# Adding epsilon to the softmax row sums: a tensor_scalar in place of a tensor_reduce over pairs

## The edit

`row_sum` had two places per row, the sum and a constant 1e-9 written once at the start, and epsilon was added by a reduction over the two. Now `row_sum` has one place per row, and an immediate 1e-9 is added by a tensor_scalar. The memset, its semaphore and its wait are gone. `row_sum` is half as large, 48 bytes per partition in place of 96.

```diff
-        row_sum = sb("row_sum", [P, CHUNKS_PER_PAIR, CHUNK_TILES, 2], F32)
+        row_sum = sb("row_sum", [P, CHUNKS_PER_PAIR, CHUNK_TILES], F32)
...
-        eps_known = sem("eps_known")
...
                 nc.scalar.activation(probs[z][:, :], score_bank(z), ACT.Exp, bias=neg_max[:, z:z + 1],
-                                     accum_out=row_sum[:, c, j, 0:1]).then_inc(exp_done, 1)
+                                     accum_out=row_sum[:, c, j:j + 1]).then_inc(exp_done, 1)
...
-            nc.vector.memset(row_sum[:, :, :, 1], 1e-9).then_inc(eps_known, 1)
-            v_.wait_ge(eps_known, 1)
...
-                nc.vector.tensor_reduce(row_eps[:, c, :], row_sum[:, c, :, :], AX, ALU.add).then_inc(eps_done, 1)
+                nc.vector.tensor_scalar(row_eps[:, c, :], row_sum[:, c, :], 1e-9, None, ALU.add).then_inc(eps_done, 1)
```

## What the kernel has to compute

```python
# attention over hash buckets: 2 batches x 8 heads, 768 tokens, head size 64
scores = scale * np.matmul(q, k.transpose(0, 1, 3, 2))
scores = np.where(mask, scores, -1000000000.0)
scores = scores - np.max(scores, axis=-1, keepdims=True)
attn = np.exp(scores)
attn = attn / (np.sum(attn, axis=-1, keepdims=True) + 1e-09)
return np.matmul(attn, v).astype(np.float32)
...
# then a dense layer pair: g = s * relu(x @ w_in)**2 + b; g @ w_out  (1536 x 512, inner 2048)
# then a mixture of 8 experts, each token to its best one (512 -> 1024 -> 512)
```

## Baseline

| what | before |
|---|---|
| median of 3 runs | 748.38 us (748.04 to 750.34) |
| profiled execution | 748.38 us, span 746.6 us |
| PE / DVE / ACT / POOL busy | 94% / 57% / 43% / 35% of the span |
| busy from 60 to 260 us: PE / DVE / ACT / POOL | 199.48 / 187.25 / 162.18 / 144.66 us |
| L838, the epsilon | x32, 148 to 150 ns each, 49.3 to 264.1 us |
| L842, the inverse | x32, 164 to 171 ns each |

### One profiled run, no edit

How to read it: one execution, slowest core, us unless ns; L and a number is a source line. 1 busy time by engine, 2 the same in 40 slices (tenths; PEclk the granted TensorE clock), 3 DMA queues, 4 the chain that set the end, 5 groups by cost and what they waited for, 6 DMA issues and landing times.

```text
span 746.6 us, 12026 instructions
## 1 busy us (share of the span) xinstructions
PE 703.5 (94%) x3809; PEld 591.6 (79%) x3809; DVE 423.2 (57%) x795; ACT 321.9 (43%) x634; POOL 264.5 (35%) x269
## 2 busy tenths in 40 slices
PE   5889999999999999999999999999964999999995
PEld 2469999999999887888888888888863788778884
DVE  0399999999999855458345645643346411331110
ACT  0078878878878842222211222221414322442221
POOL 1646777677677740035006203500001112112121
PEclk9999999999999999999999999999986999999998
DMA  9822311321341110003001100010117611101010
GB/s 277 259 64 56 106 53 53 99 59 53 95 121 56 57 57 1 0 2 113 0 1 56 56 0 0 1 58 0 57 59 252 254 57 36 50 29 58 28 58 33
DMA packets 22348, 50.80 MB, mean 68 GB/s; under 512 B 3136, under 2 KB 5312, under 8 KB 22304
## 3 DMA queue, kind: packets, MB, share of 16 engines
q1 hardware_dynamic: 19008, 42.34, 18.1%
q0 software_dynamic: 2320, 7.34, 3.0%
q10 hardware_dynamic: 976, 0.56, 0.4%
HBM read 43.95 MB, written 6.55 MB: 68 GB/s over the span
## 4 chain that ended last, share of the span: by engine, by line
PE 87%; DVE 4%; DMA 4%; SPq 2%; issue 1%; ACT 1%; ACTq 0%; POOL 0%; POOLq 0%; DVEq 0%
PE ps L1191 9%; PE ps L1210 8%; PE ps L1355 6%; PE ps L1356 6%; PE ps L1357 6%; PE ps L1337 6%; PE ps L1338 6%; PE ps L1339 6%; PE ps L1224 5%; PE ps L1225 4%; PE ps L1466 3%; PE ps L1468 3%; PE ps L1467 3%; PE ps L1426 3%; PE ps L1428 3%; PE ps L1427 3%
## 5 line engine op out<-in xcount | busy, mean ns | idle before, releaser
L677 ACT ACTIVATE relu<-ps 128x512 f32<-128x512 f32 x48 | 28.7, 598 | 190.6 <-PE ps L1339 190.6
L833 DVE TENSOR_TENSOR pt_lo<-ps,pt_hi 128x384 fp32r<-128x384 f32 x192 | 100.2, 552 | 10.2 <-ACT pt_hi L624 6.3
L624 ACT ACTIVATE pt_hi<-ps 128x384 fp32r<-128x384 f32 x192 | 87.8, 498 | 40.6 <-PE ps L1210 25.5
L613 ACT ACTIVATE probs<-ps,neg_max 128x768 f32<-128x768 f32 x96 | 87.2, 908 | 30.6 <-DVE neg_max L824 30.4
L1210 PE MATMUL ps<-cst,probs 128*128 128x128 f32 x576 | 90.3, 274 | 1.1 <-DVE pt_lo L833 1.0
L824 DVE TENSOR_REDUCE neg_max<-ps 128x1 f32<-128x768 f32 x96 | 90.9, 948 | 0.0
L1355 PE MATMUL ps<-wo_hi,g_hi 128*128 128x512 f32 x192 | 76.1, 396 | 0.6 <-DVE xt_lo L901 0.6
L1356 PE MATMUL ps<-wo_lo,g_hi 128*128 128x512 f32 x192 | 75.5, 393 | 0.0
L1357 PE MATMUL ps<-wo_hi,g_lo 128*128 128x512 f32 x192 | 75.3, 392 | 0.0
L1337 PE MATMUL ps<-xt_hi,wi_hi 128*128 128x512 f32 x192 | 75.1, 391 | 0.0
L1210 PEld LDWEIGHTS ps<-cst,probs 128*128 128x128 f32 x576 | 70.0, 144 | 6.3 <-DVE pt_lo L833 2.1
(11 more groups left out here) (156 smaller groups left out, 1505.6 us busy)
## 6 DMA issues: line engine op xcount, KB each, us to landing
w_raw<-w SPq DMA_DIRECT2D x16, 512.0 KB, 6.3
raw_k<-kT SPq DMA_DIRECT2D x32, 192.0 KB, 3.4
raw_q<-qT SPq DMA_DIRECT2D x32, 192.0 KB, 3.7
wi_raw<-w_in SPq DMA_DIRECT2D x4, 1024.0 KB, 5.0
wo_raw<-w_out SPq DMA_DIRECT2D x4, 1024.0 KB, 5.3
pair_raw<-qT SPq DMA_DIRECT2D x8, 384.0 KB, 8.9
pair_raw<-kT SPq DMA_DIRECT2D x8, 384.0 KB, 14.9
raw_v<-v SPq DMA_DIRECT2D x16, 192.0 KB, 2.4
```

Source lines behind the costliest of these rows:

```text
L833: nc.vector.tensor_tensor(pt_lo[c % 2][sl], unit(tt, h).rearrange("p (k q) -> p k q", k=3), pt_hi[c % 2][sl].bitcast(F32), ALU.subtract).t ...
```

## Forecast, written ahead of the run

TensorE was taken to bound the attention stage, VectorE close behind. Holds of 2.1 us a pair less 1.1 us of room, over seven pairs, plus 1 to 2 us for the last, gave 9 us: from about 748.3 to 757 us (751 to 764).

## Measured

The edit cost 1.0% of the run time.

The change made the kernel slower: 757.11 us (755.89 to 757.7, 4 runs) against 749.21 us (748.04 to 750.34, 4 runs), a ratio of 1.0103 with a 95% interval of 1.008 to 1.0128. The profiled execution took 757.69 us, with a span of 755.9 us where it was 746.6 us.

A forecast was written before the change was run, and what follows sets the result against it.

The forecast's parts named there:

- That the path set by TensorE has VectorE close behind it: Attention stage, 60 to 260 us: TensorE bounds it, busy 199.5 of 200 us, with VectorE close behind at 187.3 us.
- That the instruction's own size and the missing memset are worth nothing: Epsilon addition: a 0.15 us reduction, 32 times, becomes an operation of about the same length; one memset goes; worth nothing.
- That the new instruction is held until GpSimd's current one ends: Epsilon on VectorE: an SBUF to SBUF tensor_scalar waits for GpSimd's instruction; one over 12 elements took 1229 ns, another 173.
- That three elements, an odd count, might escape the hold: Strongest way to the other side: an epsilon of three elements isn't held, and the time stays at 748.3 us.
- The holds of a pair, 1.4 + 0.4 + 0.3 + 0.0 = 2.1 us: Attention stage: a head pair's four epsilons meet GpSimd instructions and cost about 2.1 us together, read from the trace.
- The 1.4 us one: Hold of the epsilon from 154.54 us to the end of GpSimd's 1.83 us split at 155.96, 1.4 us.
- The one priced at 0.0: The meeting among a pair's four that was expected to cost 0.0 us.
- The two small ones: The meetings of a pair priced at 0.4 us (161.63 to 162.05 us) and 0.3 us.
- That VectorE's room takes back 1.1 us of it, the sum of its waits: Attention stage: VectorE's real waits, 7.8 us or about 1.1 us per head pair, are all its room and absorb that much.
- 1.0 us or a little more for seven pairs, and 1 to 2 us for the last: Attention stage: loss for each of seven pairs, and for the last, whose four meet the weight splits; 9 us in all.
- the side: Whole kernel: slower, with chance 0.84, against 0.13 for within 0.3% and 0.03 for faster.

## Afterwards

### Why the prediction was right, and which terms were off

The main cause is the kind of instruction: the addition of epsilon became a tensor_scalar from SBUF to SBUF, and VectorE held that, each time it met one, until the GpSimd instruction under way had ended (up to 1.78 us), where a tensor_reduce in its place took 0.15 us. Put alone into the old kernel the tensor_scalar took 756.95 us against 751.18 us; with a tensor_reduce in its place in the changed kernel it was 749.4 us. With GpSimd's long splits cut from 768 to 64 columns the changed kernel took 748.43 us, and its instruction lasted 0.16 to 0.45 us in the loop over the first seven pairs in place of 0.15 to 1.78 us. By the trace the attention stage lost 9.1 us from its first epsilon to its last (214.8 to 223.9 us).

The forecast was 757 us (751 to 764), the measurement 757.11 us. Step by step:

- **That the path set by TensorE has VectorE close behind it.** Right. After one hold the exponential stood for 1.57 us behind VectorE, and TensorE's weight loads for 0.47 and 0.25 us. The busy time of TensorE hides this (199.5 of 200 us before, 198.7 us after); its number of matmul records in those 200 us shows it, 1398 before and 1340 after, 4% fewer.
- **That the instruction's own size and the missing memset are worth nothing.** Right: with all of the change but the tensor_scalar the ratio to the kernel before was 0.9985 (0.9959 to 1.0012).
- **That the new instruction is held until GpSimd's current one ends.** Right. It was read from a single row of the kernel before, where one of two tensor_scalars over 12 elements took 1229 ns and ended with a GpSimd instruction. In the kernel after, an epsilon that began at 145.09 us ended at 146.82, and GpSimd's split of k at 146.78. The kernel before held more evidence than that row: VectorE's tensor_copy of 512 elements from SBUF to SBUF, 48 times, took 0.41 to 0.43 us in the 38 that met no GpSimd instruction, and 0.84 to 1.93 us in the 10 that began inside one. Each of the 10 ended 0.28 or 0.29 us behind it, as 330.05 + 1.43 = 331.48 and 329.69 + 1.51 = 331.20 us:

```profile
L968 DVE CAST g_hi<-gp x48: 414/427/1929, 275.7 to 534.0; 128x512 fp32r<-128x512 f32 x48
...
330.05 1.43 DVE L968 CAST g_hi<-gp 128x512 fp32r<-128x512 f32 x1
...
329.69 1.51 POOL L540 TENSOR_TENSOR wi_lo<-wi_raw,wi_hi 128x512 fp32r<-128x512 f32 x1 [0.18 <-POOL wi_hi L469]
```

  Not every tensor_scalar is held: the mask's, which reads PSUM, took 473 to 485 ns each of 42 times in the kernel before, also inside GpSimd's 1.83 us split (from 154.61 us, the split from 154.13 us). Whether its source is the reason wasn't tested. The Trainium skill, "SBUF — State Buffer", section "Who interferes with whom", says that a VectorE instruction in a 2-port mode and a GpSimd instruction exclude each other for a whole instruction, and names tensor_scalar among those that can be in it and tensor_reduce, on trn2, as one that never is; the trace agrees, with 1.73 us against 0.15 us.
- **That three elements, an odd count, might escape the hold.** It didn't happen, nor with every second element read (up to 1.78 us). The Trainium skill, "VectorE: DVE Perf Modes", section "What auto-detection actually checks", asks for a 2-port mode that the outermost dimension longer than one be even on both sides, or equal; 3 and 3 are equal, and the runs agree, with holds of up to 1.78 us.
- **The holds of a pair, 1.4 + 0.4 + 0.3 + 0.0 = 2.1 us.** Too small: 2.9 us more than when free. The four terms count each instruction from its start, with the 0.15 us that it takes anyway; without that the reading was 1.7 us, and the miss is 1.2 us. The 1.4 us one came as it was read (1.42 us long, 1.27 us more than when free). The one priced at 0.0 became the longest: 1.73 us, 1.58 us more than free. In the kernel before this epsilon fell into the gap between two GpSimd instructions, as these rows of its timelines show:

```profile
138.62 1.83 POOL L485 TENSOR_TENSOR qa<-q_scaled,qb 64x768 fp32r<-64x768 f32 x1 [0.18 <-POOL q_scaled L469]
140.63 1.85 POOL L489 TENSOR_TENSOR kb<-raw_k,ka 64x768 fp32r<-64x768 f32 x1 [0.18 <-POOL qa L485]
...
140.48 0.15 DVE L838 TENSOR_REDUCE row_eps<-row_sum 128x3 f32<-128x6 f32 x1
```

  The gap is 0.18 us wide (140.45 to 140.63). With the other holds VectorE stood later against GpSimd, and its epsilon began 0.15 us behind the start of the second split. Plain work of 1.3 us put behind the fourth chunk's epsilon alone moved it to the same spot (145.01 us against a split that began at 144.87). The two small ones shrank to 0.0 and 0.1 us in the same way.
- **That VectorE's room takes back 1.1 us of it, the sum of its waits.** The reason was wrong, and the size too small. Plain work of 0.60 us in each of four places, 2.4 us in a pair, cost 0.08 us for a pair and nothing measurable in all (ratio 0.9986). Nor is VectorE's idle time the bound: before, it was idle for 12.75 of the 200 us, 1.8 us for a pair. Work of 2.9 us in two pieces, of 1.3 and 1.6 us, cost 1.36 us for a pair, nearly the same as the holds (1.40 us), and the kernel took 759.03 us; the piece of 1.3 us alone cost 0.66 us for a pair. Room isn't one sum for a pair: each place takes in a piece of at least 0.6 us, the one of the 1.6 us piece 0.9 us, and what is longer reaches TensorE. By this estimate the holds cost (1.27 - 0.6) + (1.58 - 0.9) = 1.35 us, and 0.1 us or less for the other two.
- **1.0 us or a little more for seven pairs, and 1 to 2 us for the last.** From the first epsilon of one pair to that of the next, the first pair lost 1.2 us (its second epsilon started with GpSimd idle and took 0.15 us), the next five 1.4 us each and the seventh 1.0 us, 9.1 us together. The last pair lost nothing: its first epsilon met a split of v and the other three splits of the weights, for 0.2 to 0.85 us more each, within what a place takes in, and the lag stayed at 9.7 to 9.8 us through them (from 246.09 and 255.88 us to 264.09 and 273.80 us).

So the 9 us came out of errors that cancelled. By the prediction's own sum the holds were 0.8 us too small for a pair and the room 0.4 us too small, so each pair was charged too little, and the last pair was charged and cost nothing. The mechanism and the side were right for the stated reason; the closeness of the figure, 757 to 757.11, was luck. It also hangs on the start: the forecast set out from 748.4 us, the median of three runs, while the kernel before had 749.21 us beside the result and 751.18 us in 27 later runs. The rise of the medians was 7.9 us, and 5.8 us with the tensor_scalar alone in the old kernel, so the time lost is less certain than its cause.

Whether the instruction would escape the hold with its output in PSUM wasn't tried.

### What to carry to other kernels

Before a small VectorE operation is exchanged for another, ask which kind it is and what GpSimd does at that moment, not how many elements it has: here 3 elements cost 0.15 us as a tensor_reduce and up to 1.78 us as a tensor_scalar. A hold shows in the trace as a long duration of a short instruction, not as a wait, so compare min and max of a line with one form, and lay the end beside GpSimd's timeline. Price a stall of a near-critical engine piece by piece against what each place can take in, not as a sum against the engine's idle time, and expect the phase between the engines to move once the first stall is there.

### What the runs showed of the hardware that was not expected

- Not every instruction from SBUF to SBUF with one input is held: the reciprocal over the same 3 elements stayed at 164 to 171 ns in the kernel before, 32 times, also inside a GpSimd instruction (0.17 us from 156.79 us, within a split from 156.13 to 157.96 us). And the holder can be GpSimd's tensor_scalar as well as its tensor_tensor (49.94 to 50.60 us, against a GpSimd tensor_scalar that ended at 50.57, in the kernel after).
- A small VectorE instruction occupies the engine for less than its duration: behind the 0.15 us epsilon the next one started after 0.06 to 0.07 us (154.15 to 154.21 us in the kernel with a 0.68 us reduction added behind each epsilon), and behind that reduction after 0.60 us. Durations summed over a line overstate what a tightly queued VectorE has spent: in that kernel VectorE had 19.8 us more work from 60 to 260 us, by durations, and was busy for 10.3 us more.
